# Second feed-forward stage: the output rows of a group written by one VectorE operation

## The edit

In the second stage VectorE writes the output rows of a group in one multiplication of bank 4 by the factors, read from `meta` and broadcast over 128 columns. ScalarE's four activations and VectorE's copy of the factors for them (`out_scale`) are gone. VectorE does it at step 1, behind its low half of that step; it waits there for the sums (`x`) and for the landed scatters (`free`), as ScalarE did. The step that overwrites `meta` waits for the rows now. Behind the last group the places come ahead of the rows.

```diff
--- before.py
+++ after.py
@@ -799,8 +799,6 @@
                     act.activation(hh[c], ps[:, c % 4, :], ACT.Relu).then_inc(f.hhi, 1)
                     if c == 1 and pm == 0:
                         y_copy(g)
-                    if c == 1 and pm == 1:
-                        post_rows(1, g)
                     if c == 3:
                         if pm == 0:
                             post_square(g)
@@ -849,7 +847,6 @@
                     body(1, 1, 1, (1, 0))
                     for s in range(2, EARLY):
                         body(1, s, s % 2, (1, s - 1))
-            post_rows(1, last)
 
 
         @block.vector
@@ -1380,7 +1377,7 @@
 
                 dve.wait_ge(FF[m].meta, s + 1)
                 if post is not None and post[0] == 1:
-                    dve.wait_ge(RT[2].k, s)
+                    dve.wait_ge(RT[2].rows, s)
                     dve.wait_ge(RT[2].pos, s)
                 elif post is not None:
                     fchs[0].wait()
@@ -1388,13 +1385,13 @@
                 fchs[m](dve.tensor_copy(meta[:, :, :], meta_next[:, :, :]))
                 fchs[m].wait()
 
-            def out_scale(g, last_rows=None):
-
-                if last_rows is not None:
-                    dve.wait_ge(RT[1].rows, last_rows)
-                else:
-                    dve.wait_ge(RT[2].rows, g)
-                dve.tensor_copy(t4[:, 2, 0:4], meta[:, :, 0]).then_inc(RT[2].k, 1)
+            def out_rows(g):
+
+                dve.wait_ge(RT[2].x, g + 1)
+                if not isinstance(g, int) or g > 0:
+                    dve.wait_ge(RT[2].free, g)
+                TT(rows[1][:, :, 0:D], ps[:, 4, :].rearrange("p (c k) -> p c k", c=4),
+                   bc_e(meta[:, :, 0], D), ALU.mult).then_inc(RT[2].rows, 1)
 
             def out_places(g):
 
@@ -1451,7 +1448,7 @@
                 fch.wait()
                 place_out(1, 4, 0, fch, tv(14, 4))
 
-            def body(m, s, j, post=None, part=None, e=None, was=None, hook=None, seen=False):
+            def body(m, s, j, post=None, part=None, e=None, hook=None, seen=False):
 
                 f, fch, (pm, g) = FF[m], fchs[m], post or (None, None)
                 for c in range(FCH):
@@ -1465,8 +1462,8 @@
                         next_low(e, c - 5)
                     if c == 0 and pm is not None:
                         fchs[pm].wait()
-                    if c == 0 and pm == 1:
-                        out_scale(g, was)
+                    if c == 1 and pm == 1:
+                        out_rows(g)
                     if c == 3 and pm == 1:
                         out_places(g)
                     if c == 3 and pm == 0:
@@ -1543,13 +1540,13 @@
                     x_low(1, 0, 0)
                     meta_fetch(1, 0, 2)
                     body(1, 0, 0, (0, last))
-                    body(1, 1, 1, (1, 0), was=total, hook=lambda c: final_table(1, c))
+                    body(1, 1, 1, (1, 0), hook=lambda c: final_table(1, c))
                     for s in range(2, EARLY):
                         body(1, s, s % 2, (1, s - 1))
                     even_out(1)
             fchs[1].wait()
-            out_scale(last)
             out_places(last)
+            out_rows(last)
 
 
         @block.tensor
```

## The computation

```python
def _moe2_ref(x, w_gate, w1, w2):          # x (22912, 128), w1 (8, 128, 1024), w2 (8, 1024, 128)
    logits = x @ w_gate
    expert_idx = np.argmax(logits, axis=1)
    probs = ...                            # softmax of the logits
    gate_w = probs[np.arange(N), expert_idx]
    for e in range(E):
        mask = expert_idx == e
        xe = x[mask]
        h = np.maximum(xe @ w1[e], 0.0)
        ye = h @ w2[e]
        out[mask] = gate_w[mask, None] * ye
```

## Where the time went without the edit

| | us |
|---|---|
| median of three runs | 1453.13 (1450.7 to 1454.15) |
| the profiled execution | 1457.76, span 1456.1 |

### One profiled run, no edit

How to read it: one execution, slowest core, us unless ns; L and a number is a source line. 1 busy time by engine, 2 the same in 40 slices (tenths; PEclk the granted TensorE clock), 3 DMA queues, 4 the chain that set the end, 5 groups by cost and what they waited for, 6 DMA issues and landing times.

```text
span 1456.1 us, 46758 instructions
## 1 busy us (share of the span) xinstructions
PE 1360.8 (93%) x14154; PEld 1055.1 (72%) x14155; DVE 1055.7 (73%) x4173; ACT 907.1 (62%) x2581; POOL 565.7 (39%) x609
## 2 busy tenths in 40 slices
PE   9899898887899999999999999899999999999994
PEld 7788797776677777777777777577777777677773
DVE  3349989898888888888888887765555555555553
ACT  5367667666577777777777676455555555555552
POOL 1005667667533333333333333243333333333333
PEclk9989999897999999999999999999999999999998
DMA  5755574332412122212221112221111111111110
GB/s 164 214 176 181 165 222 131 108 114 78 136 46 73 58 73 58 73 58 68 58 73 44 45 46 54 80 72 48 51 45 49 49 42 49 44 51 47 47 51 26
DMA packets 78620, 119.00 MB, mean 82 GB/s; under 512 B 13071, under 2 KB 44537, under 8 KB 78537
## 3 DMA queue, kind: packets, MB, share of 16 engines
q1 hardware_dynamic: 58553, 74.01, 17.9%
q0 software_dynamic: 19840, 43.99, 9.3%
q10 hardware_dynamic: 144, 0.00, 0.0%
HBM read 77.59 MB, written 41.01 MB: 81 GB/s over the span
## 4 chain that ended last, share of the span: by engine, by line
PE 53%; DVE 27%; issue 11%; ACT 4%; DVEq 3%; DMA 2%; POOL 0%; ACTq 0%; SPq 0%; POOLq 0%
PE ps L1837 7%; PE ps L1838 7%; PE ps L1839 7%; PE ps L1819 7%; PE ps L1821 7%; PE ps L1820 7%; DVE arena L1459 5%; PE ps L1608 2%; PE ps L1633 2%; PE ps L1762 2%; DVE arena L1320 2%; PE ps L1682 1%; DVEq L1374 1%; PE ps L1599 1%; PE ps L1731 1%
## 5 line engine op out<-in xcount | busy, mean ns | idle before, releaser
L799 ACT ACTIVATE arena<-ps 128x512 f16<-128x512 f32 x736 | 431.7, 598 | 362.1 <-PE ps L1821 356.3
L1459 DVE SCALAR_TENSOR_TENSOR arena<-ps,arena 128x512 f16<-128x512 f32 x736 | 495.0, 687 | 190.1 <-ACT arena L799 178.9
L1837 PE MATMUL ps<-W,arena 128*128 x2944 | 536.2, 221 | 16.0 <-DVE arena L1459 13.9
L1838 PE MATMUL ps<-W,arena 128*128 x2944 | 534.8, 221 | 0.0
L1839 PE MATMUL ps<-W,arena 128*128 x2944 | 534.5, 221 | 0.0
L1837 PEld LDWEIGHTS ps<-W,arena 128*128 128x128 f16 x2944 | 287.9, 98 | 93.2 <-issue 34.9
L1838 PEld LDWEIGHTS ps<-W,arena 128*128 128x128 f16 x2944 | 287.9, 98 | 60.1
L575 POOL DMA_INDIRECT sorted<-arena,posi x184 | 180.1, 979 | 337.4 <-DVE posi L1031 287.4
L575 POOL DMA_INDIRECT out<-kT,posi x184 | 179.0, 973 | 326.8 <-DVE posi L1403 274.8
L1839 PEld LDWEIGHTS ps<-W,arena 128*128 128x128 f16 x2944 | 288.1, 98 | 0.0
L1819 PE MATMUL ps<-arena,W 128*128 128x512 f16 x736 | 281.2, 382 | 6.5 <-DVE arena L1320 3.2
(11 more groups left out here) (253 smaller groups left out, 2029.6 us busy)
## 6 DMA issues: line engine op xcount, KB each, us to landing
arena<-sorted SPq DMA_DIRECT2D x96, 260.0 KB, 2.6
W<-in_k SPq DMA_DIRECT2D x28, 384.0 KB, 3.9
W<-in_v SPq DMA_DIRECT2D x28, 384.0 KB, 4.5
W<-in_q SPq DMA_DIRECT2D x28, 384.0 KB, 5.2
wst<-in_moe_w SPq DMA_DIRECT2D x16, 512.0 KB
wst<-in_moe_w POOLq DMA_DIRECT2D x16, 512.0 KB, 4.5
sorted<-padrow SPq DMA_DIRECT2D x18, 260.0 KB, 2.6
sorted<-arena,posi POOLq DMA_INDIRECT x184
```

The costliest lines, as they stand in the source:

```text
L799: act.activation(hh[c], ps[:, c % 4, :], ACT.Relu).then_inc(f.hhi, 1)
L1459: STT(hl[c], ps[:, c % 4, :], 0.0, hh[c], ALU.max, ALU.subtract).then_inc(f.hlo, 1)
L1837: mm(out, hh[c][:, at], wh, start=first, stop=False, skip_group_check=True)
L1838: mm(out, hh[c][:, at], wl, start=False, stop=False, skip_group_check=True)
```

## Timing with the edit

Change in run time: -0.25%.

| | before | after |
|---|---|---|
| median of 20 runs, us | 1453.91 (1450.70 to 1458.19) | 1450.64 (1444.66 to 1452.55) |
| ratio after / before | | 0.9975, 95% interval 0.9965 to 0.9985 |
| span of the profiled execution, us | 1456.1 | 1444.2 |
| busy DVE / ACT, us | 1055.7 / 907.1 | 1083.0 / 866.0 |
| span ahead of the first feed-forward input activation | 352.77 | 344.90 |

The kernel is 0.25% faster, 3.3 us by the medians. The two profiled spans differ by 11.9 us, but 7.87 us of that lie ahead of both feed-forward stages, where nothing was changed. The last five rows of the table cut the span at ScalarE's copy of a group's input (the input activation), which comes once in a group.

A forecast was written before the change was run, and what follows sets the result against it. TensorE was taken to bound the second stage. 0.5 us less behind the last group and some 0.45 us less where scatters land late, 1.0 us in sum, gave 1452.2 us, range 1449.8 to 1454.8 us.

The forecast's parts named there:

- the late group: Second stage, where scatters land late: TensorE's one wait of 2.1 us for the row writes shrinks by some 0.45 us.
- TensorE sets the pace and ordinary groups don't change: Second feed-forward stage: TensorE is full, the down product has 1.0 us to spare, so no group gets shorter.
- No group gets longer: Second stage, 46 groups: VectorE has time free for the 0.7 us row write, so none gets longer.
- The tail behind the last group: After the last group: 1.41 us become about 0.2 us (places first) and 0.7 us, so 0.5 us less.
- The strongest way to the other side: VectorE's wait for landed scatters holds up its low halves by 0.2 us in each of 46 groups: 1462 us; slower 0.09.

## Looking back

### Why the time lay inside the range while one term of the sum was a fifth of its size

- **The main cause of the 3.3 us** (1453.91 to 1450.64, by the medians) is one late group. In the kernel before, one group of the second stage, its 29th, has its scatters late, so the next row write comes late and TensorE waits 2.1 us for it. After the change 2.3 us of that delay are gone from the trace and 0.58 us behind the last group. With the rows and places of the kernel before written to two buffers in turn, and the four activations left on ScalarE, the late group cost nothing, and the kernel took 1451.27 us where the kernel before took 1454.67 beside it: ratio 0.9974, next to the change's 0.9975. With two buffers and the change together the ratio was 0.9973.
- **TensorE sets the pace and ordinary groups don't change.** Right. The prediction saw 1.0 us to spare between ScalarE's row write and the down product that needs the bank, and a VectorE with time free. Ordinary groups, from one of ScalarE's copies of a group's input to the next, take 10.97 to 10.98 us before and after; VectorE's row write takes 0.68 us where 0.7 was forecast. ScalarE's 1.15 us bought nothing there.
- **"No group gets longer" was wrong for one group.** In the third interval of the second stage VectorE also builds a table, and it has no time free: TensorE waits 0.6 us for the row write. The interval is 14.28 us in the kernel before, in that with two buffers and in that with the load held too long, and 14.73 to 14.75 us in the three profiled kernels that have the change.
- **The tail behind the last group.** Right: 0.5 us forecast, 0.58 us measured from the last copy of a group's input to the start of the last scatter (16.44 to 15.86 us).
- **The late group. This step failed in its size.** The prediction knew of one group in which the row write waits for landed scatters and TensorE for the rows, and gave the change 0.45 us there, the shorter write alone. It gained 2.3 us: two intervals around that group took 24.54 us before and 22.22 after, ordinary ones 21.95. What was missed is how the delay is made. GpSimd is late by 2.8 us with its second scatter in that group, in both kernels. Worked out from the two traces: the places come 0.34 us earlier, since ScalarE no longer holds VectorE's low halves of steps 2 and 3 ahead of them, and with them all four scatters; the last scatter then starts 0.95 us ahead of the issue of the next 260 KB load instead of 0.58 us, and lands 2.3 us after its start instead of 3.6; and from landing to the first down product it takes 0.9 us instead of 1.35. The three come to about 2.1 us; the last 0.2 us of the 2.3 was not followed.
- **The load that holds the last scatter** is shown apart from VectorE's row write: with GpSimd made late in all 46 groups and the load held back in the kernel before, the last scatter landed in 2.2 us instead of 3.4 and the time fell from 1573.16 to 1522.16 us. In the plain kernel before, with the load held back and GpSimd late in the one group only, its scatters landed in 2.2 to 2.3 us too. The Trainium skill, page "DMA: Bandwidth & Descriptors", section "Queues, rings and completion order", says that each DMA engine takes turns between the queues that have work for it, a packet at a time. The traces agree in that the scatter ends late beside a load: 3.4 and 3.6 us with the load 0.55 to 0.58 us behind the scatter, 2.2 to 2.3 us with it 0.95 us behind or out of the way; the turns themselves were not looked at. Where between 0.58 and 0.95 us the edge lies was not measured.
- **The strongest way to the other side**, VectorE standing in the wait for landed scatters and holding its low halves back, is real but small. In the changed kernel VectorE waits so for 0.8 us, in the late group alone. With GpSimd made late in all 46 groups the wait did hold the low halves and the places behind it, and a group took 11.3 us instead of 10.97: 1479.17 us, 28 us over the changed kernel itself. ScalarE's way was the longer one even so, 13.6 us a group and 1573.16 us in the kernel before made late in the same way.
- **The forecast time** was inside its range partly by luck. The sum took 1.0 us off 1453.13, the median of three runs; the median of twenty was 1453.91. From there the same sum gives 1452.9 us, 2.3 us above the 1450.64 measured, and not 1.6. The pieces measured come to 2.39 us in the 43 intervals and 0.58 us in the tail, less some 0.45 us that the change costs in the third interval: about 2.5 us. The interval of the ratio, 0.15% to 0.35% or 2.2 to 5.1 us, holds that. So the change is small but real, where the prediction had it far below the spread of the runs.
- **What is no part of it**: 7.87 us of the 11.9 us between the two profiled spans lie ahead of the feed-forward stages, a stretch that took 344.90 to 355.28 us in the eight profiled kernels, all alike there. The sum of the second stage's first three intervals, 37.46 us before and 36.41 after, follows TensorE's clock more than the change. Behind 3.2 us without products its granted clock was 0.50, 1.2 of 2.4 GHz, from about 922 to 929 us before, and from about 915 to 918 us after, and the first interval was 12.10 and 11.07 us. With two buffers in the kernel before TensorE had the same pause, 3.3 us, the clock stayed at 1.00, and the first interval was 9.78 us. Which of these comes is not settled by the change: it was both ways among the kernels that have it, and among those that don't.

Open is why GpSimd is idle for 3.08 us between those two scatters, in the same group whenever its stream is the original one or has only other buffers. Nothing that it waits for shows in the trace; moving it was not tried.

### What to carry to other kernels

An average slack per group hides the one group that has none. Look through the intervals of a steady stage for the single odd one, and take its wait apart to the first late event: a change that moves every link of that chain a little gains the sum of all of them, and a DMA that slips ahead of a load gained 1.3 us at once here. The engine that takes work over can have such a group as well: VectorE was free in all groups but one, and lost 0.45 us there. Freed engine time was worth nothing where the engine had slack, but time saved between landed scatters and the next row write was worth its full length in the group that was late. A rare stall can be studied by making it happen in every group: 3 us became 94 us, though there the stall also fed on itself from group to group.

### What the runs showed of the hardware

- A scatter of 128 rows of 512 bytes landed 2.2 to 2.3 us after its instruction's start where the next 260 KB load on another queue was issued 0.95 us behind that start or later, and 3.4 to 3.6 us after it where that load was issued 0.55 to 0.58 us behind it. A few took about 3 us with no load so near (3.3 us for the one that started at 1421.39 us in the kernel before); what held them was not looked at.
- A pause of 3.2 to 3.3 us in TensorE's products was followed by a granted clock of 0.50 for about 3 and 7 us in two traces, and by 1.00 throughout in another of nearly the same kernel.
- A multiplication of 128x512 fp32 from PSUM by a factor broadcast over each 128 columns, to rows of 130 floats apart in SBUF, took 0.68 us on VectorE in one instruction; four activations of 128x128 took ScalarE 1.14 us.
